# Attention and two expert layers: expert 0's first two tiles of each layer placed ahead of the loops, loaded by a count

**Profile.** The page is one execution under the profiler, slowest core; times in us unless marked ns, Lnnn a source line. Parts: engine busy times, 40 slices in busy tenths (PEclk is TensorE's granted clock), DMA queues, the critical chain, the costliest instruction groups (busy, mean ns, idle before and its releaser), DMA issues.

```text
span 1570.5 us, 29990 instructions
## 1 busy us (share of the span) xinstructions
PE 1469.3 (94%) x10718; PEld 1367.0 (87%) x10719; DVE 833.3 (53%) x1714; ACT 537.1 (34%) x802; POOL 189.6 (12%) x173
## 2 busy tenths in 40 slices
PE   7999999999992999999999999965999999999996
PEld 7999999999991988898989989864988988999995
DVE  5677777676762545636446545433335555334532
ACT  4455445444551414323324324123123233122310
POOL 1001101100135000101011100011101111001100
PEclk9999999999995999999999999986999999999998
DMA  3443324323315123414442323124144134144111
GB/s 99 122 141 90 124 75 133 113 77 126 106 35 213 27 95 94 138 47 143 141 146 81 97 86 90 41 72 157 47 145 149 37 135 149 47 155 148 44 42 40
DMA packets 127926, 159.04 MB, mean 101 GB/s; under 512 B 54284, under 2 KB 101388, under 8 KB 119696
## 3 DMA queue, kind: packets, MB, share of 16 engines
q1 hardware_dynamic: 115984, 125.03, 26.2%
q0 software_dynamic: 11760, 33.25, 5.6%
q10 hardware_dynamic: 144, 0.28, 0.1%
HBM read 120.95 MB, written 43.69 MB: 105 GB/s over the span
## 4 chain that ended last, share of the span: by engine, by line
PE 93%; DVE 2%; DMA 2%; issue 1%; SPq 1%; POOL 0%; ACT 0%; DVEq 0%; POOLq 0%; ACTq 0%
PE ps L1164 11%; PE ps L1166 11%; PE ps L1165 11%; PE ps L1076 10%; PE ps L1178 10%; PE ps L1179 9%; PE ps L1180 9%; PE ps L1046 7%; PE ps L1018 3%; PE ps L1142 2%; PE ps L1019 2%; PE ps L1020 2%; PE ps L1032 2%; PE ps L1135 1%; PE ps L1062 1%
## 5 line engine op out<-in xcount | busy, mean ns | idle before, releaser
L1164 PE MATMUL ps<-xT_hi,w_hi 128*128 128x256 f32 (+1 forms) x1376 | 396.4, 288 | 67.4 <-DVE xT_lo L923 64.6
L1166 PE MATMUL ps<-xT_lo,w_hi 128*128 128x256 f32 (+1 forms) x1376 | 391.0, 284 | 0.0
L1165 PE MATMUL ps<-xT_hi,w_lo 128*128 128x256 f32 (+1 forms) x1376 | 390.8, 284 | 0.0
L1164 PEld LDWEIGHTS ps<-xT_hi,w_hi 128*128 128x128 f32 x1376 | 266.8, 194 | 72.5 <-DVE xT_lo L923 67.3
L625 ACT ACTIVATE hT_hi<-ps 128x512 fp32r<-128x512 f32 (+1 forms) x172 | 97.7, 568 | 649.1 <-PE ps L1166 649.1
L935 DVE SCALAR_TENSOR_TENSOR hT_lo<-ps,hT_hi 128x512 fp32r<-128x512 f32 (+1 forms) x172 | 112.3, 653 | 346.6 <-ACT hT_hi L625 346.6
L1165 PEld LDWEIGHTS ps<-xT_hi,w_lo 128*128 128x128 f32 x1376 | 267.0, 194 | 1.2
L1166 PEld LDWEIGHTS ps<-xT_lo,w_hi 128*128 128x128 f32 x1376 | 266.7, 194 | 0.0
L1178 PE MATMUL ps<-w_hi,hT_hi 128*128 128x512 f32 x640 | 253.3, 396 | 0.0
L1179 PE MATMUL ps<-w_lo,hT_hi 128*128 128x512 f32 x640 | 250.5, 391 | 0.0
L1180 PE MATMUL ps<-w_hi,hT_lo 128*128 128x512 f32 x640 | 250.0, 391 | 0.0
(11 more groups left out here) (156 smaller groups left out, 1887.7 us busy)
## 6 DMA issues: line engine op xcount, KB each, us to landing
w_raw<-w SPq DMA_DIRECT2D x64, 1024.0 KB, 6.7
qk<-qk_in SPq DMA_DIRECT2D x64, 320.0 KB, 3.9
xs<-routed SPq DMA_DIRECT2D x156, 128.0 KB, 3.1
vv<-v_in SPq DMA_DIRECT2D x32, 256.0 KB, 3.2
routed<-nobody_row SPq DMA_DIRECT2D x16, 264.0 KB, 3.6
v_last<-v_last_in SPq DMA_DIRECT2D x32, 64.0 KB, 2.9
xs<-routed SPq DMA_DIRECT2D x24, 64.0 KB, 3.7
out<-ys,id_i POOLq DMA_INDIRECT x46
```

What stands on the lines that cost most here:

```text
L1164: t_.matmul(o, hi[:, k, cols], xT_hi[:, k, 0:w * P], start=(k == 0), stop=False)
L1165: t_.matmul(o, lo[:, k, cols], xT_hi[:, k, 0:w * P], start=False, stop=False)
L1166: last = t_.matmul(o, hi[:, k, cols], xT_lo[:, k, 0:w * P], start=False, stop=(k == KT - 1))
```

**Timings so far.**

| | us |
|---|---|
| median of 3 runs | 1574.86 (1572.29 to 1576.04) |
| profiled execution | 1572.51 |
| its span | 1570.5 |
| TensorE busy in the span | 1469.3 (94%) |
| VectorE busy | 833.3 (53%) |
| ScalarE busy | 537.1 (34%) |
| GpSimd busy | 189.6 (12%) |

**Computes.**

```python
def moe(x, w_gate, w1, w2):            # E, D, F = 8, 512, 1024; N = 4608 rows
    logits = x @ w_gate
    e_idx = np.argmax(logits, axis=1)
    gate_w = softmax(logits)[np.arange(N), e_idx]
    for e in range(E):
        mask = e_idx == e
        h = np.maximum(x[mask] @ w1[e], 0.0)
        out[mask] = gate_w[mask, None] * (h @ w2[e])   # layer 1 also times sigmoid(x @ w_output_gate)[:, e]
    return out
```

**Patch.** One unit of two tiles of expert 0 stands ahead of the loops of every engine in each layer. Its rows are the first 256 of expert 0's region, a fixed address. Before the last batch (layer 0) or the routing of the last unit (layer 1) is placed, VectorE compares expert 0's next free row with 256 (`rows_here`): if all 256 rows have a place, SyncE waits for the scatters of the earlier batches or units alone (`needed` = 1), else also for the last scatters and expert 0's fill (`needed` = 2). The weight pieces of expert 1 are issued behind this load. VectorE makes the fill rows by themselves (`make_fill`) and the plan after the first unit's rows. Expert 0 has at least 4 tiles in the plan and one pair fewer in its loop. The first unit of layer 0 routes nothing, so the indices of the routing passes move down by one. The nobody rows that are written in advance cover tiles 1 to 3 of expert 0's region instead of tile 1.

```diff
             for l in range(2):
-                sp.wait_ge(s_plan[l], 1)
-
+                sp.wait_ge(s_late[l], 1)
+                needed = sp.value_load(late[l][0:1, 0:1], min_val=1, max_val=2)
                 if l == 0:
-                    sp.wait_ge(s_sent, 16 * B * RT)
+                    sp.wait_ge(s_sent, 16 * RT * (B - 1))
                 else:
                     n = all_units(sp, 0)
+                    wait_alone(sp, s_sent2, n * 32 - 16)
+                    wait_alone(sp, s_xsfree[0], n + 1)
+                wait_alone(sp, s_gate[l], needed)
+                load_blocks(0, 2, l)
+
+                if l == 0:
+                    sp.wait_ge(s_lgsb, B)
+                    sp.wait_ge(s_xold, B)
+                else:
                     wait_alone(sp, s_Y[0], n * 2)
                     sp.wait_ge(s_wlo, (E + 1) * PIECES)
-                    for c in range(PIECES):
-                        load_piece(sp, c, E + 1, 1)
-                    wait_alone(sp, s_sent2, n * 32 + 48)
-                sp.wait_ge(s_fill_first[l], 16)
+                for c in range(PIECES):
+                    load_piece(sp, c, l * E + 1, 1)
+                sp.wait_ge(s_plan[l], 1)
+                sp.wait_ge(s_gate[l], 2)
...
+            def rows_here(l):
+
+                v_.tensor_scalar(late_f[l][:, :], next_row[l][0:1, 0:1], float(2 * P), None,
+                                 ALU.is_lt).then_inc(s_gate[l], 1)
+                dve.wait_ge(s_gate[l], 1)
+                v_.tensor_scalar(late[l][:, :], late_f[l][:, :], 1.0, None, ALU.add).then_inc(s_late[l], 1)
...
             def send_fill(l):
-                pool.wait_ge(s_plan[l], 1)
+                pool.wait_ge(s_fillrow[l], 1)
                 for e in range(E):
                     scatter(routed[l], last_row, fill_i[l][:, e:e + 1], nobody_row[:, :],
-                            s_fill[l] if e else s_fill_first[l])
+                            s_fill[l] if e else s_last[l])
+                pool.wait_ge(s_last[l], LAST[l])
+                pool.sem_inc(s_gate[l], 1)
...
-                if l == 0:
-                    v_.memset(away[:, :], 0.0).then_inc(s_ys[0], 2)
-                else:
-                    v_.memset(id_i[:, :], int(NOBODY)).then_inc(s_ys[1], 2)
-                v_.memset(meta[:, :, :], 0.0).then_inc(s_xsfree[l], 1)
+                if l == 1:
+                    n = all_units(dve, 0)
+                    rows_here(1)
+                    take_logits(n)
+                    choose_next(n)
+                    route_b_next(n)
+                    make_fill(1)
                 rows_T(0, 0)
                 rows_T(0, 1)
                 xT_lo_part(0, 0)
                 xT_lo_part(0, 1)
-                dve.wait_ge(s_xsfree[l], 1)
                 take_meta(0)
-                expert_loops(dve, l, unit, wait=False)
-                if l == 0:
-                    n = all_units(dve, 0)
-                    take_logits(n)
-                    choose_next(n)
-                    route_b_next(n)
-                    make_plan(1)
+                make_plan(l)
+                unit(2, 0, 0, 0, 0, 0)
+                expert_loops(dve, l, unit)
...
+                pe.wait_ge(s_wlo, (l * E + 1) * PIECES)
+                unit(2, 0, 0, 0, 0, 0)
                 expert_loops(pe, l, unit, start=new_expert)
```

More of the change, by code:

```diff
@@ L119, in build_program @@
         tiles_i = sb("tiles_i", [1, E], I32)
+        first = sb("first", [1, E])
+        min_tiles = sb("min_tiles", [1, E])
+        pairs_f = sb("pairs_f", [1, E])
+        rows_i = sb("rows_i", [1, E], I32)
+        late_f = [sb(f"late_f{l}", [1, 1]) for l in range(2)]
+        late = [sb(f"late{l}", [1, 1], I32) for l in range(2)]
         units_f = sb("units_f", [1, E])
@@ L246, in build_program @@
         s_plan = [sem(f"s_plan{l}") for l in range(2)]
-        s_fill_first = [sem(f"s_fill_first{l}") for l in range(2)]
+        s_late = [sem(f"s_late{l}") for l in range(2)]
+        s_last = [sem(f"s_last{l}") for l in range(2)]
+        s_gate = [sem(f"s_gate{l}") for l in range(2)]
+        s_fillrow = [sem(f"s_fillrow{l}") for l in range(2)]
         s_fill = [sem(f"s_fill{l}") for l in range(2)]
@@ L283, in build_program @@
         MADE = 12
+        LAST = (16 * RT + 16, 32 + 16)
         def expert_loops(eng, l, body, start=None, wait=True):
@@ L291, in expert_loops @@
                     n = eng.value_load(plan[l][0:1, bass.ds(pair * 2 + par, 1)], min_val=1, max_val=CAP // (2 * P))
-                    u0 = eng.value_load(plan[l][0:1, bass.ds(pair * 2 + (par + E), 1)], min_val=0, max_val=UNITS)
+                    u0 = eng.value_load(plan[l][0:1, bass.ds(pair * 2 + (par + E), 1)], min_val=0, max_val=UNITS) + 1
                     odd = eng.value_load(plan[l][0:1, bass.ds(pair * 2 + (par + 3 * E), 1)], min_val=0, max_val=1)
@@ L301, in all_units @@
         def all_units(eng, l):
-            return eng.value_load(plan[l][0:1, 3 * E - 1:3 * E], min_val=E, max_val=UNITS)
+            return eng.value_load(plan[l][0:1, 3 * E - 1:3 * E], min_val=E, max_val=UNITS) + 1
         def wait_alone(eng, semaphore, value):
@@ L313, in load_piece, with routes @@
             eng.dma_start(w_raw[par][:, c * PC:(c + 1) * PC], w12[bass.ds(g * P, P), c * PC:(c + 1) * PC]).then_inc(s_raw[c], 16)
+        def routes(l, u):
+            return l == 0 and not isinstance(u, int)
         def has_next(eng, l, par, pair):
             guard = ExitStack()
-            if l == 1 and par == 1:
+            if par == 0:
+                guard.enter_context(eng.If(pair > 0))
+            elif l == 1:
                 guard.enter_context(eng.If(pair < E // 2 - 1))
@@ L353, in _ @@
                 for e in range(E):
-                    sp.dma_start(routed[l][e * CAP + P:e * CAP + 2 * P, :], nobody_row[:, :]).then_inc(s_pre[l], 16)
+                    for t in range(1, 2 if e else 4):
+                        sp.dma_start(routed[l][e * CAP + t * P:e * CAP + (t + 1) * P, :], nobody_row[:, :]).then_inc(s_pre[l], 16)
                 load_pairs(pairs_loaded, pairs_loaded + 1)
@@ L361, in _ @@
             load_pairs(pairs_loaded, HEADS // 4)
-            sp.wait_ge(s_lgsb, B)
-            sp.wait_ge(s_xold, B)
-            for c in range(PIECES):
-                load_piece(sp, c, 1, 1)
             def load_blocks(row, w, l):
@@ L392, in load_rows @@
                 def load_rows(w, par, pair, u, j, u0, l=l):
-                    sp.wait_ge(s_xsfree[l], u + 1)
-                    load_blocks((pair * 2 + par) * CAP + j * (2 * P), w, l)
+                    row = sp.value_load(rows_i[0:1, bass.ds(pair * 2 + par, 1)], min_val=0, max_val=(E - 1) * CAP)
+                    wait_alone(sp, s_xsfree[l], u)
+                    load_blocks(row + j * (2 * P), w, l)
                     if w == 2:
@@ L422, in _ @@
                 n = all_units(sp, l)
-                sp.wait_ge(s_xsfree[l], n + 1)
+                sp.wait_ge(s_xsfree[l], n)
                 load_blocks(0, 2, l)
@@ L459, in scatter, with send_batch @@
                                      bounds_check=last, oob_is_err=False).then_inc(done, 16)
-            def send_batch(b):
+            def send_batch(b, done=s_sent):
                 wait_alone(pool, s_pos, b + 1)
                 for t in range(RT):
-                    scatter(routed[0], last_row, pos_i[:, t:t + 1], x_old[:, t, :], s_sent)
+                    scatter(routed[0], last_row, pos_i[:, t:t + 1], x_old[:, t, :], done)
             def split_lo_first(c):
@@ L469, in split_lo_first @@
                 g.tensor_tensor(w_lo[0][:, cols], w_raw[0][:, cols], w_hi[0][:, cols], ALU.subtract).then_inc(s_wlo, 1)
-            pool.wait_ge(s_pre[0], 16 * E)
-            pool.wait_ge(s_pre[1], 16 * E)
+            pool.wait_ge(s_pre[0], 16 * (E + 2))
+            pool.wait_ge(s_pre[1], 16 * (E + 2))
             with pool.Fori(0, B - 2) as b:
@@ L479, in _ @@
                 split_lo_first(c)
-            send_batch(B - 1)
+            send_batch(B - 1, s_last[0])
             def send_fill(l):
-                pool.wait_ge(s_plan[l], 1)
+                pool.wait_ge(s_fillrow[l], 1)
                 for e in range(E):
                     scatter(routed[l], last_row, fill_i[l][:, e:e + 1], nobody_row[:, :],
-                            s_fill[l] if e else s_fill_first[l])
+                            s_fill[l] if e else s_last[l])
+                pool.wait_ge(s_last[l], LAST[l])
+                pool.sem_inc(s_gate[l], 1)
             send_fill(0)
@@ L491, in _, with send_next @@
             scatter(routed[1], last_row, id_i[:, 0:1], nobody_row[:, :], s_sent2)
-            def send_next(w, par, pair, u, j, u0):
-                wait_alone(pool, s_ysout, u + 1)
-                wait_alone(pool, s_pos2, u + 1)
+            def send_next(w, par, pair, u, j, u0, done=s_sent2):
+                wait_alone(pool, s_ysout, u)
+                wait_alone(pool, s_pos2, u)
                 for t in range(2):
```

(97 more changed lines are left out.)

**Estimate beforehand.** TensorE was taken to set the end, nearly full except for waits ahead of each expert layer. Gains of 21.0, 23.0 and 2.5 us made 46.5, less 10 given back: about 36.5 us gained, so 1538 us, range 1528 to 1552.

**Effect.** The edit saved 3.0% of the run time.

The changed kernel takes 1526.03 us (median of 4 runs, 1523.18 to 1528.63); the kernel before, beside it, 1573.57 us (1571.68 to 1576.04). The ratio is 0.9697 with a 95% interval of 0.9673 to 0.9720: 47.5 us less. The spans of the two profiled executions, 1570.5 and 1521.5 us, differ by 49.0.

A forecast was written before the change was run, and what follows sets the result against it.

The forecast's parts named there:

- the start of layer 0: First layer's start: with expert 0's rows loaded early, TensorE starts near 489.5 us instead of 510.54, a gain of 21.0 us.
- the start of layer 1: Second layer's start: with expert 0's rows loaded early, TensorE starts near 1056.2 us instead of 1079.15, gaining 23.0 us.
- the empty routing pass: First layer: the routing pass with nothing to route goes; logits 1.97 us, with transposes and ranks some 2.5 us gained.
- Given back: Both layers: weight pieces beside the first unit make splits and second unit's rows 3 us late; loop entries 2 us; 10 total.
- The feared collision: Second unit of each layer: its rows queue behind four weight pieces taking some 27 us, coming about 3 us late.
- The other side: Both layers: count says no, weight pieces start some 20 us later and hold up the second unit; end near 1585 us.

**Why the prediction was wrong.**

The prediction said 1538 us (1528 to 1552), as a sum of four terms: 21.0 us at the start of layer 0, 23.0 at the start of layer 1, 2.5 for the empty routing pass, less 10 us given back. Measured: 1526.03 us, 47.5 us less than before. Direction and mechanism were right; one term was mis-sized.

**The main cause.** At each layer start TensorE had waited for the places, the last scatters, the fill, the plan, loop registers and the load of the rows. Now the first unit's rows are loaded before the last places are known, and ahead of the next expert's weights. By the traces TensorE starts 3.1 us behind the places in place of 25.2 in layer 0, and 3.9 in place of 27.1 in layer 1. Both halves are needed. With the count (the comparison that lets the rows go early) made to say no, so that the rows come late, the kernel took 1553.9 us; with the rows loaded early but behind the weights, 1551.9; with both undone, 1558.9. So early rows are worth 28 us ahead of the weights and some 7 behind them (these 7 are not clear of noise), and undoing both costs 33 of the 47.5 us.

**What is left with both undone**, 14 us (1573.0 to 1558.9), is the rest of the change: no three register loads of the loops ahead of the first rows (499.5 to 502.5 us in the trace before), the plan behind the rows, the empty pass, and in layer 1 weights that no longer wait for the plan. With both undone they were issued 5.3 us ahead of layer 1's places instead of 3.0 behind them, and the first rows behind them landed in 4.8 us instead of 7.8. By the trace of that run the starts lie 2.8 and 7.6 us nearer to the places than before, and the pass adds 2.5, together 12.9 (the two spans differ by 11.2). These parts were not taken apart by runs of their own, except for the plan: set ahead of the rows again in the changed kernel it cost 2.6 and 1.7 us of start by the trace, less the 0.5 us wait at layer 1's second unit, and 3.0 us by the medians, with overlapping intervals.

**The starts.** Predicted 21.0 and 23.0 us, measured 23.6 (510.58 to 486.96) and 23.2 (27.1 less 3.9 behind the places). VectorE's chain from the places to the first product had been put at 4.1 us; it takes 3.1 and 3.9. Of the extra 2.6 us in layer 0, 1.0 is this shorter chain. The other 1.6 are places that came out earlier, at 483.83 instead of 485.43 us, after attention's last products had ended at 476.15 instead of 478.55 us. Those products vary by more than that among changed kernels alone (last section), so nothing shows that the change made the 1.6 us.

**The empty pass.** Predicted 2.5 us. From TensorE's start to the logits of the second unit of layer 0 it is 36.6 us before and 34.1 after: 2.5.

**The step that failed: "Given back".** It read four weight pieces at 6.7 us each as 27 us in a row, had the second unit's rows queue behind them, and added 3 us in each layer; and it charged 2 us at each loop entry. But 6.7 us is the median time of one piece from issue to landing, and pieces in flight together share that time. In the kernel before, the four pieces of a layer start, issued within 1.4 us, took 4.7 to 13.2 and 6.1 to 15.6 us, not 27. In the changed kernel the slowest took 12.6 and 14.8 us, well inside a first unit that takes about 25 us. TensorE waited 0.0 and 0.5 us at the second units, and no issue wait was added at the loops (one of 2.5 us after, one of 2.76 before). So 0.5 us came in place of 10. With 23.6 + 23.2 + 2.5 - 0.5 = 48.8 the sum meets the 49.0 us between the two spans.

The feared collision exists: with the weights issued only behind the plan and the last scatters, the second units' rows took 12.2 us to land in place of about 3, TensorE also waited 4.3 us inside layer 0's first unit behind the splits of the late pieces, and the kernel took 1541.4 us. What kept it away is that the weights start early enough to be through first.

The page "DMA: Bandwidth & Descriptors" of the Trainium skill lists, in its section "Bandwidth", 425 GB/s for a load of 16 MB that GpSimd issues; by that rate 4 MB are an estimate of 10 us. The trace, where SyncE issues the pieces, is near that rate: 425 to 434 GB/s from 482.6 to 487.2 us in layer 0, and 361 to 423 from 1027 to 1040 us in layer 1, with scatters beside them.

**The other side.** The prediction's strongest way to a slower kernel was a count that says no in both layers, at 1585 us. Forced, it gave 1553.9: even that way is faster than before. The weights then came late, but TensorE waited for nothing at either second unit. And they no longer ran beside the last scatters: these landed in 2.8 us, against 7.4 before and 7.5 when the weights were put ahead again. Scatters and weights come from different queues (GpSimd's and SyncE's), and yet the scatters land later beside the weights; whether the weights lose as well was not taken apart. The same page of the Trainium skill says, in "Queues, rings and completion order", that each DMA engine takes turns between the queues that have work for it; the 2.8 and 7.5 us agree.

**What to carry to other kernels.**

When a stage's first data can be had before the stage's plan is known, load it at a fixed place and give it the front of the queue; here an early load gained 28 us ahead of 4 MB of bulk data, and behind it some 7 that are not clear of noise. When you price transfers that are issued together, add up their bytes at the rate that the trace shows, not their times to landing. A chain of waits that names a scatter or a load by its duration may be naming the bulk transfer beside it.

**What the runs showed of the hardware.**

The last 40 numerator products of attention are the same in all kernels, but their time differs by up to 4 us. Chain of waits of the changed kernel, of the one with the plan ahead, and of the one with both count and weight order undone:

```profile
469.00 7.15 PE ps L1124 x40
```

```profile
468.94 4.82 PE ps L1124 x40
```

```profile
470.07 8.82 PE ps L1124 x40
```

The granted clock goes with it: from 468 to 480 us it was 0.62, 0.92 and 0.54 in these three. Stretches of the kernel before and after (us, busy time and count of PE, PEld, DVE, ACT, POOL; granted clock, DMA share, GB/s):

```profile
466.00:470.00 4.00, 2.69 (x20) 2.20 (x19) 0.65 (x2) 1.65 (x2) 3.09 (x4) 0.97 0.50 193
470.00:474.00 4.00, 4.00 (x20) 3.78 (x20) 0.00 (x0) 0.53 (x1) 3.69 (x3) 0.50 0.32 115
```

```profile
466.00:470.00 4.00, 2.69 (x21) 2.20 (x20) 0.66 (x2) 2.18 (x2) 3.08 (x4) 1.00 0.53 203
470.00:474.00 4.00, 4.00 (x25) 3.72 (x23) 0.94 (x3) 0.00 (x0) 3.98 (x2) 0.61 0.29 106
```

TensorE had idled a third of the time from 466 to 470 us; then the clock fell to half (1.2 of 2.4 GHz), before 470 us in the kernel before and a little after it in the changed one. The products that still ran at full clock make 1.7 of the 2.4 us by which these products ended earlier; they had also started 0.7 us earlier. In the kernel with the plan ahead TensorE had been as idle (2.69 of the 4 us busy), but the clock stayed full up to 478 us; what sets the moment is not shown. A difference of that size at the end of a stage says nothing of a change.

Nor does it all reach the next stage. With the plan ahead the products ended 2.4 us earlier than in the changed kernel (473.76 and 476.15 us), but the places came out at the same time (483.78 and 483.83). One VectorE operation on the way to them (`shifted`) took 3.38 us there, 1.05 in the changed kernel and 0.20 before. In both of the longer cases it ended 0.1 us behind GpSimd's split of expert 0's weights (479.7 us); before, that split was over 0.7 us ahead of it. Why it ends with the split was not tested.
